# Linear attention and two FFN layers: the opening reordered, and batch 1's y moved to x on chip

### What does this kernel compute?

```python
# r, k, v, w: (4, 8, 768, 48); u: (8, 48)
for t in range(S):
    cur = einsum('bhd,bhe->bhde', u * k[t], v[t])
    y[t] = einsum('bhd,bhde->bhe', r[t], state + cur)
    state = w[t][..., None] * state + einsum('bhd,bhe->bhde', k[t], v[t])
x = y.transpose(0, 2, 1, 3).reshape(3072, 384)
h = x @ w_in                                  # 384 x 2048
x = where(h > 0, h, exp(min(h, 0)) - 1) @ w_out     # 2048 x 384
h = x @ w2_in
out = (h * sigmoid(h)) @ w2_out
```

### What was edited?

The opening does the levels of group 0, then those of groups 1 and 2 back to back; casts of pieces 10 to 12 come after group 3's y. On SyncE the load of `nat` for half 2 and of batch 3's r, k, w stand behind the stores of batch 0's y; GpSimd's low part of piece 10 goes from slot (1, 2) to slot (2, 0), and those of 11 and 12 one slot later. Of x's first half tile only batch 0's columns come from DRAM; batch 1's y is moved head by head from `yt` into `xn` by DMAs on chip (SyncE issues heads 0 to 5, ScalarE 6 and 7), and isn't stored to DRAM.

```diff
--- before.py
+++ after.py
@@ -177,6 +177,23 @@
             hi, lo = ((win_hi, win_lo), (wout_hi, wout_lo))[kind]
             return (w[:, p].rearrange("p a b -> p (a b)") for w in (hi, lo))
 
+        def stored(batches):
+
+            if isinstance(batches, int) and batches < 2:
+                return 32 * batches
+            return 32 * batches + 48
+
+        def move_x(eng, j, h):
+
+            at, a, q = HD * h, h % 2, h // 2 - 2 * j
+            done = 0
+            while done < HD:
+                c, p = (at + done) // 128, (at + done) % 128
+                n = min(HD - done, 128 - p)
+                rows = HOFF * a + done
+                eng.dma_start(xn[p:p + n, c, C:2 * C], yt[rows:rows + n, j, q]).then_inc(S[f"x_stored{j}"], 16)
+                done += n
+
         block = ctx.enter_context(nc.Block())
 
 
@@ -258,7 +275,7 @@
             def load_first_x(cols, batches, loaded):
 
                 for j in range(2):
-                    sp.wait_ge(S[f"x_stored{j}"], 32 * batches)
+                    sp.wait_ge(S[f"x_stored{j}"], stored(batches))
                 src = x_d.rearrange("(c p) (i t) -> i p c t", p=128, t=TOK)[0, :, :, cols]
                 sp.dma_start(xn[:, :, cols], src).then_inc(S[loaded], 16)
 
@@ -291,7 +308,7 @@
                     ready(KC * n, "x_lo_ready")
 
                 if layer == 0:
-                    ready(32 * BATCH * (i + 1), "x_stored0", "x_stored1")
+                    ready(stored(BATCH * (i + 1)), "x_stored0", "x_stored1")
                 else:
                     ready(16 * (i + 1), "z_stored")
                 src = (x_d if layer == 0 else z_d).rearrange("(c p) (i t) -> i p c t", p=128, t=TOK)[i]
@@ -341,23 +358,27 @@
             load_dt(2, 2)
             store_coef(0)
             load_first_diag(0)
+            store_x(0, 0)
+            store_x(0, 1)
+            ready(SUMS, "prod_ready")
+            sp.dma_start(nat[:], nat_d[2]).then_inc(S["nat_loaded"], 16)
             ready(2 * DOUBLE + 2, "dt_chain")
             load_dt(3, 3)
-            ready(SUMS, "prod_ready")
-            sp.dma_start(nat[:], nat_d[2]).then_inc(S["nat_loaded"], 16)
-            store_x(0, 0)
-            store_x(0, 1)
             ready(2, "y_done")
             load_v(2, 0)
+            sp.wait_ge(S["w_lo_ready"], 4 * RAW)
+            load_first_x(slice(0, C), 1, "x_early")
+            sp.wait_ge(S["yt_ready"], 3)
+            for h in range(4):
+                move_x(sp, 0, h)
+            sp.wait_ge(S["yt_ready"], 4)
+            for h in range(4, 6):
+                move_x(sp, 1, h)
+            store_coef(1)
+            load_first_diag(1)
             ready(4 * DOUBLE + 2, "dt_chain")
             load_dt(4, 0)
-            store_x(1, 0)
-            store_x(1, 1)
-            store_coef(1)
             load_weight(13)
-            sp.wait_ge(S["w_lo_ready"], 4 * RAW)
-            load_first_x(slice(0, HALF), AHEAD // 2, "x_early")
-            load_first_diag(1)
             load_v(3, 1)
             load_weight(14)
             ready(6 * DOUBLE + 2, "dt_chain")
@@ -375,8 +396,8 @@
             load_v(5, 1)
             layers(sp, ffn)
             sp.wait_ge(S["z_stored"], 16 * (2 * TILES + KC - 1))
-            sp.wait_ge(S["x_stored0"], 32 * BATCH * TILES)
-            sp.wait_ge(S["x_stored1"], 32 * BATCH * TILES)
+            sp.wait_ge(S["x_stored0"], stored(BATCH * TILES))
+            sp.wait_ge(S["x_stored1"], stored(BATCH * TILES))
             sp.wait_ge(S["c_stored"], 16 * 2 * TILES)
 
 
@@ -719,11 +740,16 @@
             def slot1(gr, turn, i, b, j):
 
                 act.wait_ge(S["y_done"], gr + 1)
-                need(act, S[f"x_stored{j}"], 32 * turn)
+                need(act, S[f"x_stored{j}"], stored(turn))
                 early = is_tile(i, 0) and b < AHEAD // 2
                 y = y_early[j] if early else y_ps
                 nc.scalar.copy(yt[:, j].rearrange("p q t -> p (q t)"), y[0:ROWS]).then_inc(S["yt_ready"], 1)
                 if early:
+                    if b == 1 and j == 1:
+                        act.wait_ge(S["w_lo_ready"], 4 * RAW)
+                        act.wait_ge(S["yt_ready"], gr + 1)
+                        for h in range(6, HEADS):
+                            move_x(act, 1, h)
                     return
                 dst = x_d.rearrange("(p a e) (i b t) -> i b a e p t", a=2, e=HD, b=BATCH, t=C)
                 act.wait_ge(S["yt_ready"], gr + 1)
@@ -775,6 +801,9 @@
 
             def high_first_x(cols, parts, loaded):
                 act.wait_ge(S[loaded], 16)
+                if loaded == "x_early":
+                    for j in range(2):
+                        act.wait_ge(S[f"x_stored{j}"], stored(2))
                 nc.scalar.copy(x_hi[:, :, cols], xn[:, :, cols]).then_inc(S["x_hi_ready"], parts)
 
             def expo(layer, v, f):
@@ -863,13 +892,19 @@
                     act.wait_ge(S["s_updated"], BATCH * PAIRS // 2)
                     slot(0, 0, 0)
             low_weight(EARLY - 1)
-            for gr in range(AHEAD):
-                high_weight(0, EARLY + gr)
-                if gr < AHEAD - 1:
-                    slot(0, (gr + 1) // 2, 2 * ((gr + 1) % 2))
-                first_state(gr)
-                slot(0, gr // 2, 2 * (gr % 2) + 1)
-            high_weight(0, EARLY + AHEAD)
+            high_weight(0, EARLY)
+            slot(0, 0, 2)
+            slot(0, 1, 0)
+            high_weight(0, EARLY + 1)
+            for j in range(2):
+                first_state(j)
+                slot(0, 0, 2 * j + 1)
+            slot(0, 1, 2)
+            for j in range(2):
+                first_state(2 + j)
+                slot(0, 1, 2 * j + 1)
+            for k in range(2, AHEAD + 1):
+                high_weight(0, EARLY + k)
             slot(0, 2, 0)
             high_first_x(slice(0, HALF), 2, "x_early")
             high_weight(0, EARLY + AHEAD + 1)
@@ -1062,13 +1097,17 @@
                 split_weight(k)
                 if k == EARLY - 3:
                     slot(0, 0, 0)
+            keys_values(0, 0, 0, 0, kv_early[0], 2)
             slot(0, 0, 2)
-            for gr in range(AHEAD):
-                b, j = gr // 2, gr % 2
-                keys_values(b // 2, gr, b % 2, j, kv_early[j], 2)
-                values(b // 2, gr, b, j)
-                if gr < AHEAD - 2:
-                    slot(0, (gr + 2) // 2, 2 * ((gr + 2) % 2))
+            slot(0, 1, 0)
+            keys_values(0, 1, 0, 1, kv_early[1], 2)
+            values(0, 0, 0, 0)
+            values(0, 1, 0, 1)
+            slot(0, 1, 2)
+            for j in range(2):
+                pe.wait_ge(S["yt_ready"], j + 1)
+                keys_values(0, 2 + j, 1, j, kv_early[j], 2)
+                values(0, 2 + j, 1, j)
             slot(0, 2, 0)
             up(0, 0, 0, True)
             up(0, 0, 1, True)
@@ -1138,7 +1177,7 @@
 
 EARLY = 8
 
-POOL_WEIGHTS = {(1, 0): (8,), (1, 1): (9,), (1, 2): (10,), (2, 0): (11,), (2, 1): (12,), (2, 3): (13,),
+POOL_WEIGHTS = {(1, 0): (8,), (1, 1): (9,), (2, 0): (10,), (2, 1): (11,), (2, 2): (12,), (2, 3): (13,),
                 (3, 0): (14,), (3, 1): (15,)}
 
 FIRST_WEIGHTS = {0: 14, 2: 15}
```

### What did one profiled run look like?

One profiled execution on the slowest core, in us unless ns is written; L12 is line 12 of the kernel. 1 busy time (PEld: TensorE's weight loads), 2 busy tenths in 40 slices (PEclk: granted clock), 3 DMA queues, 4 the chain that ended last, 5 costly groups with the idle time before them and its releaser, 6 DMA issues.

```text
span 994.6 us, 25154 instructions
## 1 busy us (share of the span) xinstructions
PE 949.1 (95%) x9584; PEld 780.7 (78%) x9584; DVE 562.2 (57%) x1086; ACT 511.1 (51%) x1458; POOL 239.1 (24%) x175
## 2 busy tenths in 40 slices
PE   5668889999999999999999999999999999999998
PEld 3458888787778777778778888888888888888887
DVE  6948887877786687778634334343343433433433
ACT  4756765765766576566655455443232332322422
POOL 7972555152324414240000022420000000000000
PEclk9669999999999999999999999999999999999999
DMA  9653323443342334332103112301010010000000
GB/s 317 183 146 101 108 69 102 126 120 95 84 127 50 98 107 136 96 84 80 21 12 105 39 48 96 127 1 64 1 63 0 0 63 0 32 32 0 33 1 32
DMA packets 66239, 74.60 MB, mean 75 GB/s; under 512 B 31456, under 2 KB 46176, under 8 KB 64736
## 3 DMA queue, kind: packets, MB, share of 16 engines
q1 hardware_dynamic: 54128, 63.72, 21.2%
q10 hardware_dynamic: 12016, 9.53, 3.4%
HBM read 58.29 MB, written 14.94 MB: 74 GB/s over the span
## 4 chain that ended last, share of the span: by engine, by line
PE 85%; DVE 6%; DMA 2%; issue 2%; ACT 2%; POOL 1%; SPq 1%; ACTq 0%; POOLq 0%; DVEq 0%
PE acc_ps L1022 13%; PE h_ps L1003 13%; PE acc_ps L1024 12%; PE acc_ps L1023 12%; PE h_ps L1004 12%; PE h_ps L1005 12%; PE a_ps L922 2%; DVE rk L554 2%; PE a_ps L971 2%; PE a_ps L976 2%; PE a_ps L935 1%; PE a_ps L949 1%; PE a_ps L932 1%; DVE coef L501 1%; DMA nat<-nat_dram 1%
## 5 line engine op out<-in xcount | busy, mean ns | idle before, releaser
L1003 PE MATMUL h_ps<-x_hi,win_hi 128*128 128x512 f32 (+1 forms) x624 | 236.5, 379 | 16.9 <-DVE g_lo L618 9.8
L618 DVE TENSOR_TENSOR g_lo<-h_ps,g_hi 128x512 fp32r<-128x512 f32 (+1 forms) x208 | 134.8, 648 | 190.2 <-ACT g_hi L796 190.0
L1022 PE MATMUL acc_ps<-g_hi,wout_hi 128*128 128x512 f32 (+1 forms) x624 | 240.3, 385 | 0.0
L796 ACT CAST g_hi<-h_ps 128x512 fp32r<-128x512 f32 (+1 forms) x208 | 115.2, 554 | 232.9 <-PE acc_ps L1024 198.4
L1004 PE MATMUL h_ps<-x_lo,win_hi 128*128 128x512 f32 (+1 forms) x624 | 234.0, 375 | 0.0
L1005 PE MATMUL h_ps<-x_hi,win_lo 128*128 128x512 f32 (+1 forms) x624 | 233.8, 375 | 0.0
L1024 PE MATMUL acc_ps<-g_hi,wout_lo 128*128 128x512 f32 (+1 forms) x624 | 233.1, 374 | 0.0
L1023 PE MATMUL acc_ps<-g_lo,wout_hi 128*128 128x512 f32 (+1 forms) x624 | 233.1, 374 | 0.0
L1003 PEld LDWEIGHTS h_ps<-x_hi,win_hi 128*128 128x128 f32 x624 | 118.7, 190 | 43.4 <-issue 15.4
L1022 PEld LDWEIGHTS acc_ps<-g_hi,wout_hi 128*128 128x128 f32 x624 | 117.9, 189 | 24.3 <-issue 4.4
L1005 PEld LDWEIGHTS h_ps<-x_hi,win_lo 128*128 128x128 f32 x624 | 118.9, 191 | 20.6
(11 more groups left out here) (94 smaller groups left out, 934.8 us busy)
## 6 DMA issues: line engine op xcount, KB each, us to landing
nat<-nat_dram SPq DMA_DIRECT2D x11, 1152.0 KB, 7.4
rk<-dt_dram SPq DMA_DIRECT2D x24, 448.0 KB, 5.4
stage<-wt_dram SPq DMA_DIRECT2D x19, 384.0 KB, 3.1
wb<-dt_dram SPq DMA_DIRECT2D x24, 224.0 KB, 3.6
v_sb<-v_dram SPq DMA_DIRECT2D x24, 192.0 KB, 3.5
a_sb<-coef_dram SPq DMA_DIRECT2D x288, 2.0 KB
z_dram<-ys SPq DMA_DIRECT2D x6, 768.0 KB, 4.9
xn<-z_dram SPq DMA_DIRECT2D x6, 768.0 KB, 5.2
```

Of the source, the lines that this page charges most:

```text
L618: nc.vector.tensor_tensor(g_lo[:, f % 2, cols], h_ps[f % 2][:, cols], g_hi[:, f % 2, cols].bitcast(F32), ALU.subtract).then_inc(S["g_lo_re ...
L796: nc.scalar.copy(g_hi[:, f % 2, cols], h_ps[f % 2][:, cols]).then_inc(S["g_hi_ready"], 1)
L1003: nc.tensor.matmul(h, win_hi[:, p, c, of], x_hi[:, c, cols], start=(c == 0), stop=False)
L1022: nc.tensor.matmul(acc, wout_hi[:, f // 2, f % 2, of], hi, start=(f == 0), stop=False)
```

### What were the times without the change?

| | |
|---|---|
| measured, median of 3 (lowest, highest) | 995.22 us (994.4, 995.67) |
| profiled execution | 996.42 us, span 994.6 us |
| busy: PE, DVE, ACT, POOL | 949.1, 562.2, 511.1, 239.1 us |
| PE busy from 40 to 52 us, 52 to 66 us, 66 to 100 us | 8.86, 6.03, 30.09 us |
| granted TensorE clock in the same stretches | 0.50, 0.50, 0.92 |
| DVE busy from 52 to 66 us, 66 to 100 us, 100 to 140 us | 5.05, 25.17, 33.70 us |
| group 1's coefficients copied by ACT | 36.80 to 39.76 us |
| group 1's y in yt; group 3's y in yt | 47.08 us; 52.81 us |
| load of nat for half 2 issued by SyncE | 37.49 us |
| first matmul of the FFN | 62.36 us |

### What did the forecast say?

No engine is full in the first 65 us; the first FFN step's start counts. The first exponential comes 5.6 us later, about 4.8 us remains: 1000.0 us, between 996.0 and 1003.5 in 8 cases of 10.

### What happened to the run time?

Slower: a run takes 0.88% more time than it did.

The changed kernel takes 1004.71 us (median of 5, 1003.05 to 1007.81), the kernel before 995.67 us (median of 5) beside it: ratio 1.0088, 95% interval 1.0070 to 1.0107. It is slower, by more than the forecast 4.8 us and outside the range. The profiled execution of the changed kernel took 1003.05 us, with a span of 1001.3 us, 6.7 us more than before.

What follows compares the result with a forecast made beforehand.

Steps and rivals of the forecast that it cites:

- the forecast 4.8 us: Whole kernel: most of the 5.6 us delay at ScalarE's first exponential was expected to remain, about 4.8 us.
- what holds piece 13's load: Opening: late nat load delays GpSimd's product, rescale and piece 10's low part to 65.3 us; only then may piece 13 load.
- The estimate for the first exponential: ScalarE, opening: 65.3 us, plus 4.2 for piece 13's load and 0.8 for its cast, gives 70.3 us against 64.66.
- the start of the chain: SyncE, opening: group 1's y copied by about 46 us, nat load at 48 us, taking 7.4 us; product begins at 55.5.
- Two sizes: Piece 13's load was put at 4.2 us; of the 5.6 us shift, about 4.8 us was to remain.
- The new order of levels: Opening: levels back to back bring the last yt copy forward by no more than 1 us, ScalarE still copying coefficients.
- The moves, taken alone: Batch 1's y: chip-to-chip moves, about 0.4 us issue and some 2 us flight, replace store and read-back, giving 4 to 5 us.
- The third: VectorE, opening: low part of x waits for half 2's first sums, near 61 us, so faster x buys about nothing.
- The other side: Strongest opposite case: nat lands by 49 us, pieces 13 to 15 in time, round trip saved in full: 991 us; faster 0.10.

### Why was the prediction wrong?

The direction was right, the time was not: 1000.0 us with a range up to 1003.5 was forecast, and 1004.71 measured.

**Main cause.** The load of weight piece 13 went behind the diagonal reads in SyncE's list. ScalarE has to cast that piece before its first exponential, and stood 11.8 us for it: the exponential started at 70.95 instead of 64.66 us. With that load alone issued by ScalarE the kernel took 997.9 us, ratio to before 1.0022 instead of 1.0088; in the kernel before, the same load moved behind the reads, alone, cost 0.28% (0.11 to 0.46).

**The step that failed: what holds piece 13's load.** The prediction named the right waiter, the cast before the first exponential, but let the load wait for GpSimd: `nat` for half 2 loaded late, so product, rescale and piece 10's low part late, and the place of piece 13 free at 65.3 us. GpSimd was free at 61.4 us. The load was issued at 64.86 us, by SyncE's list, which the prediction did not cost after the moves, although in the diff the load now stands behind the diagonal reads and batch 4's loads. That list adds up to the issue: the moves' issues end at 53.42, coef's store lands after 4.07, 16 reads issue in 5.8, w and r, k take 1.4 us. With nat and batch 3's loads put back early, GpSimd was free at 59.2 us, and the load still went out at 63.11; that kernel took 1002.15 us, ratio 1.0058. The wait for GpSimd is real but comes second: with the load issued by ScalarE, the moment at which GpSimd was free (61.64 us) did set it, and the first exponential was 1.2 us late, not 6.3.

**Luck.** The estimate for the first exponential, 70.3 us, came near the measured 70.95 because a wrong moment (GpSimd free at 65.3) stood near the right one (SyncE at the load at 64.86). The wrong moment came from the start of the chain. Group 1's y was expected in `yt` at about 46 us and was there at 43.3, so the nat load went out at 45.27 and not at 48 us, and it landed 6.5 us later, not 7.5; the product started at 51.76 and not at 55.5 us.

**Two sizes.** The load took 5.2 us to land where 4.2 were put in; batch 4's w and r, k were issued in the 1.4 us before it. Issued by ScalarE ahead of them, it took 3.3. Of the shift at the start, 6.3 us in the trace, all was kept (7.1 us for much of the first tile, 6.7 at the end), where the forecast kept 4.8 of 5.6. The profiled execution was 6.6 us longer than before where 4.8 were forecast; of this difference of 1.8 us, 0.7 is there at the first exponential, and the rest is what was kept.

**Three smaller steps.** The new order of levels was to bring the last copy of y forward by at most 1 us. It came 3.7 us earlier in the changed kernel (48.70 against 52.43), and 1.1 to 3.7 us earlier in the other traces with this order. The moves, taken alone, were to give back 4 to 5 us over the way by DRAM, at 0.4 us to issue and 2 to land. Counted from the last copy of y to the cast of x they gave 1.3 us beside the way by DRAM in the same order (8.8 against 10.1). With nat and batch 3's loads early that stretch was 7.1 us, against 7.5 in the kernel before, though the moves then did land after 1.8 us: SyncE issues eight of them one behind the other, from 48.09 to 54.54 us.

The third held by its end. VectorE's low part of x was to wait for half 2's sums, near 61 us, so that an earlier x buys about nothing. It started 1.0 us earlier than before (59.82 against 60.85), but took 2.37 us and not 1.36, and the first up matmul stayed at 62.34. What stood ahead of it on VectorE were half 2's sums (58.50), behind batch 3's work, which had waited for its late r, k.

The other side, 991 us if the pieces come in time, was tried by undoing the order: with nat, batch 3 and pieces 10 to 13 in their old places the kernel took 996.7 us against 997.08, ratio 0.9985 (0.9964 to 1.0007). The first exponential was then only 0.7 us earlier, as half 2's sums came at 58.72 and not at 56.09 us, behind GpSimd's product.

**What stays open.** The medians are 9.0 us apart, the two profiled executions 6.6. The profiled one is the fastest of the changed kernel's five, and no trace shows where the others spend up to 4.8 us more.

The Trainium skill, DMA: Bandwidth & Descriptors, section Issuing engines are not separate DMA queues, says that issuing from several engines saves only the sequencer's time for it, usually small beside the DMA. Here it was not small: issued by ScalarE, the load went out 3.2 us sooner (61.67 against 64.86), nearly the 3.3 us that it took to land. Nor was all of what it no longer stood behind issuing: 4.1 us were SyncE's wait for coef's store.

### What carries over to other kernels?

A load that waits for nothing is still late when the queue that issues it waits or has many small issues ahead: write out the issuing engine's list with times, and compare the moment at which the data could be loaded with the moment at which the list comes to it. Weights that an engine needs for its next step go ahead of a wait for a store and of a train of small reads. A shorter path of one input (x) is worth nothing while another input of the same step (piece 13, or the sums ahead of x's low part) comes later. A large load put off into a stretch of small transfers delays these as well, and whoever waits for them.

### What did the runs show of the hardware that was not expected?

- A move of one head on chip is not cheap to issue or quick to land. The DMA view of the changed kernel, 40 to 72 us (KB each, median us from issue to landing):

```profile
x_dram<-yt SPq DMA_DIRECT2D x4, 48.0 KB, 2.4
...
xn<-yt SPq DMA_DIRECT2D x4, 24.0 KB, 6.2
coef_dram<-coef SPq DMA_DIRECT2D x1, 64.0 KB, 4.1
xn<-yt ACTq DMA_DIRECT2D x2, 24.0 KB, 6.4
```

Each move but the first (1.00 us) held SyncE for 0.59 to 0.65 us where a diagonal read held it for 0.32, and landed after 5.2 to 6.4 us, with nat's 1152 KB and batch 3's loads in flight; 0.4 and 2 us had been put in. The coef store behind them took 4.1 us, against 1.6 for the same store in the kernel before. That the traffic made these flights long is shown by the kernel with nat and batch 3's loads early, same view:

```profile
xn<-yt SPq DMA_DIRECT2D x4, 24.0 KB, 1.8
coef_dram<-coef SPq DMA_DIRECT2D x1, 64.0 KB, 1.8
```

The issues were no quicker there: SyncE's eight took 6.45 us, against 5.52.

- TensorE's clock fell back while TensorE stood. In the changed kernel the granted clock was 0.50 (1.2 GHz) from 64 to 66 us, 0.91 to 1.00 (2.4 GHz) from 66 to 69, though the last matmul of this stretch ended at 66.42, and again 0.50 from 70 to 76 us; TensorE stood for 6.84 us, until 73.26, for the late gate (the exponential and what hangs on it). In the kernel before, and with piece 13 loaded by ScalarE, it was 1.00 from 70 to 76 us. From the first to the sixth exponential the lateness grew from 6.29 to 7.16 us; that the clock is the reason fits, but no run separates it from the rest.
